# Two matmul networks behind windowed attention: whole phases in place of interleaved steps, and the later attention moved beside the first chunk

### What is the reference?

```
scores = scale * np.matmul(q, k.transpose(0, 1, 3, 2))     # keep: pos < 4, or 0 <= row - column < 128
a = softmax(where(keep, scores, -1e9))
x = (a @ v), as [1536, 512]

h = x @ w_in                                   # [512, 2048]
x = (h * (1.0 / (1.0 + np.exp(-1.702 * h)))) @ w_out          # [2048, 512]

gate = 1.0 / (1.0 + np.exp(-(x @ w_gate)))     # [512, 1536]
out = (gate * (x @ w_val)) @ w_out2            # [1536, 512]
```

### What was edited?

The interleaved steps become phases. For each chunk all 16 up products of the first network run first, then its 16 down products, then the 24 gate and value products of the second network, then its 12 output products. The activations between are kept in SBUF as float32 (`g_raw`, 16 tiles); the output tiles share its last four. All dense products rotate over the same four PSUM banks, hidden tiles and running sums in turn. The four banks left go to attention: two for scores, one for transposes, one for the weighted values. All 64 later units run beside chunk 0, one for each 31/8 quanta, with lags of 1, 2 and 3 slots, and none beside chunk 1. For these units the normalisation moves from ScalarE to VectorE. The weights come in pairs of tiles of 1,024 columns, 34 loads a chunk, in a ring of five; four of them instead of three are split during the first attention. No matmul is added or taken away. The diff, cut to its core:

```diff
-W1, W2 = 2 * DM, 3 * DM
-PER_CHUNK = F1 + F2
+FS = F1 + F2
+UP, DOWN, GATED, OUT = 0, F1, 2 * F1, 2 * F1 + 2 * F2
+PRODUCTS = OUT + F2
+WIDTH = 2 * DM
+PER_CHUNK = PRODUCTS // 2
 STEPS = NCH * PER_CHUNK
-RING = 4
+RING = 5
 AHEAD = RING - 1
 LOADED = 2 * RING - 1
 W_PARTS = 4
+G_RING = 3
...
+SCRATCH = 1024
...
+LATE_UNITS = ALL_UNITS - CHUNK_UNITS
+HOLE, AFTER_HOLE = 33, 4 * GATED + 6
+OFF_SCORE, OFF_TRANSPOSE, OFF_WEIGH = 0, 1, 2
+OFF_NORMALISE, OFF_MASK, OFF_PT_LOW = 0, 1, 3
+OFF_PT_HIGH, OFF_EXPONENT, OFF_X, OFF_SPLIT = 2, 2, 3, 3
+N_LAG, T_LAG, W_LAG = 1, 2, 3
 def slot_base(n):
-    return 8 * n if n < HOLE else 127 + (n - HOLE) * 59 // 8
+    return 31 * n // 8 if n < HOLE else AFTER_HOLE + 31 * (n - HOLE) // 8
 def parts_at(c, q):
-    if c == NCH - 1:
+    if c > 0:
         return []
-    return [(off, n) for n in range(CHUNK_UNITS + W_LAG) for off in range(8) if slot_base(n) + off == q]
+    return [(off, n) for n in range(LATE_UNITS + W_LAG) for off in range(4) if slot_base(n) + off == q]
+def slot_of(g):
+    f = g % FS
+    return f if f < F1 else f - F1
+def squashed_beside(i):
+    if UP < i <= DOWN:
+        return i - 1 - UP
+    if GATED < i < OUT and i % 2 == 1:
+        return F1 + (i - 1 - GATED) // 2
+    return None
+def gated_beside(i):
+    if UP < i <= DOWN:
+        return i - 1 - UP
+    if GATED + 2 <= i <= OUT and i % 2 == 0:
+        return F1 + (i - 2 - GATED) // 2
+    return None
+def split_beside(i):
+    for first, n, at in ((0, F1, DOWN), (F1, F2, OUT)):
+        f = i - at + G_RING - 1
+        if 0 <= f < n:
+            return first + f
+    return None
...
-EARLY_WEIGHTS = (4, 8, 12)
+EARLY_WEIGHTS = (3, 6, 9, 12)
...
-        squashed = sb("squashed", [P, 2, CH])
-        g_hi = sb("g_hi", [P, 2, CH], F32R)
-        g_lo = sb("g_lo", [P, 2, CH], F32R)
-        out_sb = sb("out_sb", [P, CH // P, DM])
+        w_raw = sb("w_raw", [P, RING, WIDTH])
+        w_hi = sb("w_hi", [P, RING, WIDTH], F32R)
+        w_lo = sb("w_lo", [P, RING, WIDTH], F32R)
+        g_raw = sb("g_raw", [P, F1, CH])
+        out_sb = g_raw[:, F2:F1, :]
+        g_hi = sb("g_hi", [P, G_RING, CH], F32R)
+        g_lo = sb("g_lo", [P, G_RING, CH], F32R)
...
-        H_BANKS = [0, 5]
-        GATE_BANK, VALUE_BANK = H_BANKS
-        Y_BANKS = [1, 2, 3, 4]
-        ST_BANK, O_BANK = 6, 7
-        EARLY_S_BANKS, EARLY_T_BANKS, EARLY_O_BANKS, EARLY_SINK_BANK = [5, 0], [6, 1], [O_BANK, 2], 5
+        Y_BANKS = [3, 4, 1, 2]
+        S_BANKS, T_BANK, O_BANK = [5, 0], 6, 7
+        EARLY_T_BANKS, EARLY_O_BANKS, EARLY_SINK_BANK = [T_BANK, 1], [O_BANK, 2], 5
...
-            def g_high(step):
-                r = step % PER_CHUNK
-                act.wait_ge(gate_done, step + 1)
-                wait_step_over(act, step - 2)
-                act.activation(g_hi[:, step % 2, :], ps[:, gated_bank(r), :], ACT.Copy).then_inc(g_hi_done, 1)
+            def g_high(g):
+                act.wait_ge(gate_done, g + 1)
+                if g >= G_RING:
+                    wait_product_over(act, *down_product(g - G_RING))
+                act.activation(g_hi[:, g % G_RING, :], g_raw[:, slot_of(g), :], ACT.Copy).then_inc(g_hi_done, 1)
...
-            def squash(step):
-                r, c = step % PER_CHUNK, step // PER_CHUNK
-                wait_from(act, gate_done, step - 1)
-                if r < F1:
-                    act.wait_ge(hidden_done, step + 1)
-                    act.activation(squashed[:, step % 2, :], ps[:, H_BANKS[r % 2], :], ACT.Tanh, scale=0.851).then_inc(squash_done, 1)
+            def squash(g):
+                c, f = divmod(g, FS)
+                if f >= F1:
+                    act.wait_ge(gate_summed, F2 * c + f - F1 + 1)
+                    act.wait_ge(g_ready, g - F1 + 1)
+                    bank = Y_BANKS[2 * (f - F1) % KT]
                 else:
-                    act.wait_ge(gate_summed, F2 * c + r - F1 + 1)
-                    act.activation(squashed[:, step % 2, :], ps[:, GATE_BANK, :], ACT.Tanh, scale=0.5).then_inc(squash_done, 1)
+                    act.wait_ge(hidden_done, g + 1)
+                    if c > 0 and f < F2:
+                        act.wait_ge(g_ready, g - F2 + 1)
+                    elif c > 0:
+                        act.wait_ge(stored[f - F2], 16 * c)
+                    bank = Y_BANKS[f % KT]
+                act.activation(g_raw[:, slot_of(g), :], ps[:, bank, :], ACT.Tanh, scale=0.851 if f < F1 else 0.5).then_inc(squash_done, 1)
...
-            squash(0)
-            g_high(0)
...
+            def normalise(u):
+                g, h = u // GROUP % 2, u % GROUP
+                dve.wait_ge(inverted, u + 1)
+                dve.wait_ge(transposed, u - 3)
+                dve.tensor_scalar(probs_sink[:, g, h * NS:h * NS + NS], probs[:, u % 4, 2 * P:KC], inverse[:, u % 4:u % 4 + 1], None,
+                                  ALU.mult)
+                dve.tensor_scalar(probs_n[:, u % 4, :], probs[:, u % 4, 0:2 * P], inverse[:, u % 4:u % 4 + 1], None,
+                                  ALU.mult).then_inc(normalised, 1)
...
-            def gate(step):
-                dve.wait_ge(squash_done, step + 1)
-                dve.wait_ge(hidden_done, step + 1)
-                bank = gated_bank(step % PER_CHUNK)
-                dve.scalar_tensor_tensor(ps[:, bank, :], squashed[:, step % 2, :], 1.0, ps[:, bank, :], ALU.add, ALU.mult).then_inc(gate_done, 1)
-            def g_low(step):
-                slot = step % 2
-                dve.wait_ge(g_hi_done, step + 1)
-                dve.tensor_tensor(g_lo[:, slot, :], ps[:, gated_bank(step % PER_CHUNK), :], g_hi[:, slot, :].bitcast(F32),
-                                  ALU.subtract).then_inc(g_ready, 1)
+            def gate(g):
+                f = g % FS
+                dve.wait_ge(squash_done, g + 1)
+                dve.wait_ge(hidden_done, g + 1)
+                slot, bank = slot_of(g), Y_BANKS[f % KT if f < F1 else (2 * (f - F1) + 1) % KT]
+                dve.scalar_tensor_tensor(g_raw[:, slot, :], g_raw[:, slot, :], 1.0, ps[:, bank, :], ALU.add, ALU.mult).then_inc(gate_done, 1)
+            def g_low(g):
+                at = g % G_RING
+                dve.wait_ge(g_hi_done, g + 1)
+                dve.tensor_tensor(g_lo[:, at, :], g_raw[:, slot_of(g), :], g_hi[:, at, :].bitcast(F32), ALU.subtract).then_inc(g_ready, 1)
...
-                if u < CHUNK_UNITS:
-                    wait_from(pe, masked, u - 1)
-                    if s_bank(u) == EARLY_SINK_BANK:
-                        wait_from(pe, pt_ready, u - 2 * T_LAG_EARLY)
-                else:
-                    pe.wait_ge(masked, u)
-                    pe.wait_ge(pt_ready, u - 1)
+                wait_from(pe, masked, u - 1)
+                if bank == EARLY_SINK_BANK:
+                    wait_from(pe, pt_ready, u - 2 * T_LAG_EARLY if u < CHUNK_UNITS else CHUNK_UNITS)
...
-                pe.wait_ge(masked, u + 1 if u % CHUNK_UNITS == CHUNK_UNITS - 1 else u + 2)
+                pe.wait_ge(pt_ready, u)
...
+            def hidden(c, f, k):
                 if k == 0:
-                    pe.wait_ge(w_ready, W_PARTS * (step + 1))
-                    wait_from(pe, g_ready, step if r == 0 else step - 1)
-                    if r == 0:
+                    if c == 0 and f == 2:
+                        pe.wait_ge(pt_ready, CHUNK_UNITS)
+                        pe.wait_ge(x_ready, 16)
+                    elif f >= KT:
+                        pe.wait_ge(gate_done, FS * c + f - KT + 1)
+                    elif c > 0:
+                        pe.wait_ge(odd_copied if f % 2 else even_copied, 2 * (c - 1) + f // 2 + 1)
...
+                for q in range(KT * PRODUCTS):
+                    i, k = divmod(q, KT)
+                    attention_at(c, q)
+                    if c == 0 and i < 2:
+                        continue
+                    if k == 0 and i % 2 == 0:
+                        pe.wait_ge(w_ready, W_PARTS * (PER_CHUNK * c + i // 2 + 1))
+                    if i < DOWN:
+                        hidden(c, i, k)
+                    elif i < GATED:
+                        down1(c, i - DOWN, k)
+                    elif i < OUT:
+                        f, is_value = divmod(i - GATED, 2)
+                        value(c, f, k) if is_value else gate(c, f, k)
+                    else:
+                        down2(c, i - OUT, k)
...
+    def in_pairs(tiles):
+        return tiles.reshape(-1, 2, P, DM).transpose(0, 2, 1, 3).reshape(-1, P, WIDTH)
+    gated = np.stack([up(inputs["moe2_w_gate"]), up(inputs["moe2_w_val"])], axis=1).reshape(-1, P, DM)
+    w = np.concatenate([in_pairs(tiles) for tiles in (up(inputs["moe_w_in"]), inputs["moe_w_out"].reshape(F1, P, DM), gated,
+                                                      inputs["moe2_w_out"].reshape(F2, P, DM))])
```

More of the change, by code:

```diff
@@ L308, in _ @@
             for c in range(NCH):
[L309 to L320, removed]
+                for q in range(KT * PRODUCTS):
```

(73 more changed lines are left out.)

273 lines of the change are left out of this document (102 added, 171 removed).

### What does the profiler show before the change?

How to read it: one execution, slowest core, us unless ns; L and a number is a source line. 1 busy time by engine, 2 the same in 40 slices (tenths; PEclk the granted TensorE clock), 3 DMA queues, 4 the chain that set the end, 5 groups by cost and what they waited for, 6 DMA issues and landing times.

```text
span 704.6 us, 10599 instructions
## 1 busy us (share of the span) xinstructions
PE 682.7 (97%) x3634; PEld 561.9 (80%) x3634; DVE 269.3 (38%) x753; ACT 394.1 (56%) x838; POOL 358.3 (51%) x423
## 2 busy tenths in 40 slices
PE   7878899999999999999999999999999999999997
PEld 5766788887888888788888788888878888788886
DVE  7687434434533333334344443234232222311112
ACT  4788466667666665476666666655444344433321
POOL 6556345556556454366556465443344555445530
PEclk9999999999999999999999999999999999999999
DMA  6533134244333232242343422311133233332001
GB/s 174 167 111 114 72 120 134 82 147 150 118 110 100 76 105 90 80 150 93 111 142 119 161 92 93 115 61 60 60 120 114 95 119 135 96 129 90 1 1 60
DMA packets 23798, 73.41 MB, mean 104 GB/s; under 512 B 3616, under 2 KB 3616, under 8 KB 23744
## 3 DMA queue, kind: packets, MB, share of 16 engines
q1 hardware_dynamic: 23424, 72.20, 31.5%
q10 hardware_dynamic: 320, 0.52, 0.3%
HBM read 69.57 MB, written 3.15 MB: 103 GB/s over the span
## 4 chain that ended last, share of the span: by engine, by line
PE 87%; DVE 1%; ACT 1%; issue 1%; ACTq 0%
PE ps L834 22%; PE ps L835 21%; PE ps L836 21%; PE ps L909 5%; PE ps L910 5%; PE ps L911 5%; PE ps L781 1%; PE ps L819 1%; PE ps L821 1%; PE ps L820 1%; PE ps L782 1%; PE ps L792 1%; PE ps L791 1%; PE ps L828 1%; DVE ps L659 0%
## 5 line engine op out<-in xcount | busy, mean ns | idle before, releaser
L386 POOL TENSOR_TENSOR w_lo<-w_raw,w_hi 128x256 fp32r<-128x256 f32 (+1 forms) x336 | 277.3, 857 | 270.2 <-ACT w_hi L435 269.7
L834 PE MATMUL ps<-x_hi,w_hi 128*128 128x512 f32 (+2 forms) x488 | 197.2, 404 | 0.9 <-issue 0.9
L835 PE MATMUL ps<-x_lo,w_hi 128*128 128x512 f32 (+2 forms) x488 | 189.9, 389 | 0.0
L836 PE MATMUL ps<-x_hi,w_lo 128*128 128x512 f32 (+2 forms) x488 | 189.3, 388 | 0.0
L435 ACT ACTIVATE w_hi<-w_raw 128x1024 fp32r<-128x1024 f32 (+1 forms) x84 | 104.3, 1241 | 42.2 <-PE ps L911 26.3
L659 DVE SCALAR_TENSOR_TENSOR ps<-squashed,ps 128x512 f32<-128x512 f32 x84 | 58.1, 692 | 152.5 <-PE ps L836 88.5
L459 ACT ACTIVATE g_hi<-ps 128x512 fp32r<-128x512 f32 x84 | 50.1, 597 | 111.1 <-DVE ps L659 111.1
L836 PEld LDWEIGHTS ps<-x_hi,w_lo 128*128 128x128 f32 x488 | 91.7, 188 | 19.6
L834 PEld LDWEIGHTS ps<-x_hi,w_hi 128*128 128x128 f32 x488 | 91.8, 188 | 14.9 <-issue 1.7
L835 PEld LDWEIGHTS ps<-x_lo,w_hi 128*128 128x128 f32 x488 | 92.1, 189 | 12.7
L834 PE MATMUL ps<-g_hi,w_hi 128*128 128x512 f32 x192 | 75.5, 393 | 2.6 <-DVE g_lo L664 2.5
(11 more groups left out here) (82 smaller groups left out, 970.1 us busy)
## 6 DMA issues: line engine op xcount, KB each, us to landing
w_raw<-in_w SPq DMA_DIRECT2D x36, 768.0 KB, 4.4
w_raw<-in_w SPq DMA_DIRECT2D x48, 512.0 KB, 3.3
q_raw<-in_q_t SPq DMA_DIRECT2D x48, 128.0 KB, 3.8
k_raw<-in_k_t SPq DMA_DIRECT2D x44, 128.0 KB, 3.6
v_raw<-in_v_t SPq DMA_DIRECT2D x12, 256.0 KB, 4.0
out_x<-out_sb SPq DMA_DIRECT2D x12, 256.0 KB, 2.5
k_raw<-in_k_t ACTq DMA_DIRECT2D x4, 128.0 KB, 3.7
v_sink_raw<-in_v_sink SPq DMA_DIRECT2D x2, 160.0 KB, 3.4
```

The source lines that it names most:

```text
L386: pool.tensor_tensor(w_lo[:, slot, at:at + part], w_raw[:, slot, at:at + part], w_hi[:, slot, at:at + part].bitcast(F32), ALU.subtract).th ...
L834: pe.matmul(ps[:, bank, to], hi, act_hi, start=first, stop=False, skip_group_check=True)
L835: pe.matmul(ps[:, bank, to], hi, act_lo, start=False, stop=False, skip_group_check=True)
L836: return pe.matmul(ps[:, bank, to], lo, act_hi, start=False, stop=last, skip_group_check=True)
```

### What were the times without the change?

| | |
|---|---|
| median of 3 runs | 707.77 us (705.36 to 708.59) |
| span of the profiled execution | 704.6 us |
| TensorE matmul (PE) busy | 682.7 us, 97% |
| ScalarE (ACT) busy | 394.1 us, 56% |
| GpSimd (POOL) busy | 358.3 us, 51% |
| VectorE (DVE) busy | 269.3 us, 38% |
| DMA | 73.41 MB, mean 104 GB/s |
| chain that ended last | PE 87% |

### What was predicted before the run?

The prediction took TensorE to bound the kernel from about 100 to 680 us. Its terms, 707.8 - 2.5 + 1 + 1 + 2, gave about 709 us less what slack absorbs, so 708 us, range 703 to 716.

### What happened to the run time?

New time over old: 1.0169, so slower.

The changed kernel took 718.5 us (median of 4 runs, 717.94 to 719.94) against 707.68 us before: ratio 1.0169, 95% interval 1.0144 to 1.0193. It is slower by 1.7%, above the predicted range. Its profiled execution has a span of 716.9 us, before 704.6 us.

The account below looks back on a forecast made before the run.

Parts of the forecast that it names:

- TensorE bounds the kernel, and no matmul is added: From about 100 to 680 us TensorE alone sets the time; moving units moves about 1 us each, removes none.
- The waits on the gated tile's low part go: Beside the networks: TensorE's waits on the low part of the gated tile, 2.5 us in all, should go.
- The first attention ends about 1 us later, since a fourth weight tile is split there: First attention: ScalarE, busy 20.64 of 25 us, splits a fourth weight tile, 1.06 us; may end about 1 us later.
- The start of the late units costs about 1 us: First two late units: no dense matmuls cover their softmax chain, about 1 us.
- Bursts in ScalarE's queue cost 1 to 3 us in all: Chunk 0: bursts in ScalarE's in-order queue delay a transposed tile past the next transpose, 1 to 3 us in all.
- The sum: Whole kernel: 707.8 - 2.5 + 1 + 1 + 2, about 709 us less what slack absorbs, so 708 us.
- The one wait that the prediction named: Chunk 0: a transposed tile delayed past the next transpose by ScalarE's bursts, within the 1 to 3 us.
- three quarters full: Chunk 0: ScalarE's estimated load with a unit near every 3.6 us, even after losing the 0.50 us normalisation.
- The rival in the prediction: Chunk 0: each late unit stalls TensorE by 0.15 us, 64 times, about 717 us; chance of slower 0.26.

Follow-up runs that it names:

- the middle pace: Changed kernel with 48 late units beside chunk 0 and 16 beside chunk 1, one for 31/6 quanta: 713.24 us, ratio 1.0093.

### Why was the prediction wrong?

The changed kernel, with all 64 later units beside chunk 0, is called crowded here, the one with 32 units beside each of chunks 0 and 1 spread. A quantum is three matmuls.

**The main cause.** The changed kernel is 1.7% slower because all 64 later attention units run beside chunk 0, one for 31/8 quanta (some 3.6 us), and TensorE waits for their softmax and splitting chains. With the phases kept and only the units spread again, 32 beside chunk 0 and 32 beside chunk 1, the kernel took 701.5 us against 718.5 us, and TensorE's waits beside the networks fell from 12.3 to 1.1 us.

**TensorE bounds the kernel, and no matmul is added: right.** Between the first 512-column network matmul and the last, less the waits, the two kernels differ by 0.8 us in 618.

**The waits on the gated tile's low part go: right.** They were 2.5 us before and are absent from the list after. The saving is smaller than that, for the second network's first product of each chunk now waits for the low part of its input, 2.1 us in all in the crowded kernel and 1.1 us in the spread one. The rest of the change taken together is a gain: without the crowding the new kernel beats the old one by 0.8% (interval 0.5 to 1.05%). Of the 4.1 us between those two profiled executions 1.3 us are fewer waits and 2.5 us a closer spacing of the matmuls, whose cause was not looked into; which part of the change gives it isn't shown.

**The first attention ends about 1 us later, since a fourth weight tile is split there: right in direction, wrong in the reason.** In the changed kernel's profile the 29th score started 2.6 us later than before. The deeper ring placed a fourth load of 512 KB ahead of the q and k tiles of the third row of heads; ScalarE waited 3.62 us for one of those and TensorE 2.96 us behind it. Over six profiled kernels with this load order the score started 0.2 to 2.6 us later, 1.4 us on average; over seven with that load moved back it started 0.8 us earlier than before on average, although the fourth tile is split there all the same. The median gained only 1.0 us by the move in the crowded kernel and 0.8 us in the spread one, neither clear of the scatter.

**The start of the late units costs about 1 us: right.** TensorE waited 0.29 and 1.05 us there, and in the spread kernel not at all.

**Bursts in ScalarE's queue cost 1 to 3 us in all: this is the step that failed.** The sum had 2 us for it, and the waits beside the networks are 12.3 us. The one wait that the prediction named, a transpose held up by the low part of an earlier transposed tile, came to 4.0 us. The other 8.3 us stand in three waits that it left at nothing: for the only bank of weighted sums 3.4 us, for one score behind the second batch's sink keys 2.9 us, for the second network's input 2.1 us. Average load, from which the 1 to 3 us were estimated, was the wrong measure. ScalarE was estimated three quarters full and was 63% busy from 100 to 150 us (31.44 of 50 us), VectorE 74% (36.92 of 50), yet TensorE idled 4.2 us. What counts is how long one unit's chain takes through queues that hold other work in order. In one stretch of the trace, from 165.7 us on, 4.35 us passed from the sum of a group of four units to the free bank, against a slot of about 3.6 us. Three things fed this. The prediction had nothing of the first two, and of the third only the average load:

- One-off work in a slot that has no slack. VectorE split the second batch's sink keys behind the last softmax of the first batch, in the same slot as the score that needs them. TensorE waited 2.9 us. With that call moved one slot ahead the wait was 0.24 us and the time 3.9 us lower.
- VectorE operations that now read only SBUF: the low part of the gated tile and the normalisation. Beside GpSimd's subtractions they took 863 and 529 ns on average, and 727 and 348 ns with most of GpSimd's subtraction of the weights left out. Leaving it out was worth 3.6 us by the medians (3.1 us by the ratios) in the crowded kernel with the loads and the sink keys mended (709.7 against 713.4 us), in the spread kernel nothing that can be told from the scatter (700.4 against 700.6 us). Reading the gated tile from PSUM had avoided it: 691 ns on average and 0.69 us at the most, with GpSimd at work as well.
- The pace itself. With most of GpSimd's subtraction left out, one load moved back and the sink keys split earlier the crowded kernel still took 709.7 us, 9 us above the spread one. With 48 units beside chunk 0 and 16 beside chunk 1, one for 31/6 quanta, and the same two moves (GpSimd at full work) it took 707.0 us, level with the kernel before.

Moving the normalisation back to ScalarE did not help (721.3 us, with the same 12.3 us of waits): what VectorE lost, another engine of the same chain got. The Trainium skill's page "SBUF — State Buffer", section "Who interferes with whom", says that a VectorE instruction with two SBUF inputs contends with a GpSimd instruction that reads SBUF. The same section of the Trainium skill calls the shared pair of ports an exclusive lock, and says that the order of issue decides who blocks. The trace agrees for the low part of the gated tile, a subtraction of two SBUF tiles: 0.68 us at the shortest, it took 1.78 us when it started 0.12 us after a GpSimd subtraction, and ended half a microsecond after that one's end. The gating of the same tiles, with one input from PSUM, took 0.68 or 0.69 us all 84 times.

**The rival in the prediction came true in its direction and nearly in its number, not in its mechanism.** It put slower at about 717 us by 0.15 us a unit over 64 units, with a chance of 0.26. The time was 718.5, but not by an even toll: the 12.3 us of waits lie in 16 places, and there is none between 217 and 305 us at the same pace. There the second network needs a squashed and gated tile only for every second product, which is the likely reason and was not tested.

**What stays open.** With the load, the sink keys and the sink values moved and GpSimd at full work the crowded kernel stays 12.8 us above the spread one with the first two moved (11.9 us by the ratios). Of the 11.4 us between their profiled executions 7.6 us are waits beside the networks, 1.7 us lie ahead of them, and 2.0 us are a wider spacing of the same matmuls, which nothing here explains. A second bank for transposes or weighted sums would test which bank sets the limit; this wasn't tried, since all eight are in use.

### What carries over to other kernels?

Where one engine is saturated and others feed it through in-order queues, cost a denser schedule by the longest chain per slot, with its queue neighbours, and not by the average load: at 63 and 74% busy the feeders still stalled TensorE. Before packing work into one stage, list the one-off pieces (a new batch's constants, a deeper ring's first loads) and see whose slot they fall into. And when an operand moves from PSUM to SBUF, check who else uses SBUF beside it: here it made a VectorE subtraction 25% slower on average, which showed no cost in the spread kernel and about 3 us in the crowded one.

### What was not expected of the hardware?

A long wait of TensorE can cost more than itself, and does so in some executions only. In the kernel with 48 units beside chunk 0 and 16 beside chunk 1 TensorE waited 3.5 us for the sink keys, and the windows behind show a lower granted clock (columns: stretch, its length, busy us and instructions of PE, PEld, DVE, ACT and POOL, granted clock, DMA share, GB/s):

```profile
142.00:145.00 3.00, 3.00 (x20) 2.48 (x19) 2.87 (x10) 1.16 (x3) 1.79 (x3) 1.00 0.30 83
145.00:148.00 3.00, 2.35 (x13) 1.63 (x11) 0.66 (x4) 2.18 (x4) 0.78 (x2) 1.00 0.85 266
148.00:152.00 4.00, 1.15 (x4) 1.09 (x5) 2.98 (x8) 0.00 (x0) 2.48 (x3) 0.79 0.09 24
152.00:158.00 6.00, 6.00 (x32) 4.91 (x31) 3.32 (x10) 2.80 (x7) 1.81 (x2) 0.86 0.18 72
```

0.79 and 0.86 are mixes of the two levels, 1.2 and 2.4 GHz; from 152 to 158 us TensorE had no idle time and still ran part of it at the lower one. The changed kernel shows the same behind its stall in the first attention (34 to 40 us at 0.72), and none behind the wait for the sink keys (138 to 145 us at 1.00).

That wait stands in five of the profiled kernels. Behind 2.75 us (normalisation on ScalarE), 2.89 us (one load moved back) and 3.50 us (the middle pace) the granted clock fell, to 0.79 from 138 to 146 us, 0.82 from 137 to 145 us and 0.86 from 152 to 158 us. Behind 2.92 us (the changed kernel) and 2.96 us (most of GpSimd's subtraction left out) it was 1.00 from 138 to 146 us. The fall had a price: from the score to the next named wait TensorE took 13.4 us in the changed kernel and 14.5 us with the load moved back, in the same instructions.

So moving the call of the sink keys may save about 1 us more than the wait where the clock would have fallen. The 3.9 us measured for a wait of 2.9 are not explained by that in the profiled pair, where the clock didn't fall there: 1.7 us of their 4.3 us lie ahead of the networks. The extra microsecond stays open.
